# Packed values and second scores on head-sized tiles of TensorE's array, first scaled sums on ScalarE

**Trace summary.** How to read it: one execution, slowest core, us unless ns; L and a number is a source line. 1 busy time by engine, 2 the same in 40 slices (tenths; PEclk the granted TensorE clock), 3 DMA queues, 4 the chain that set the end, 5 groups by cost and what they waited for, 6 DMA issues and landing times.

```text
span 1100.6 us, 15178 instructions
## 1 busy us (share of the span) xinstructions
PE 1089.3 (99%) x6087; PEld 910.1 (83%) x6087; DVE 656.1 (60%) x1245; ACT 377.2 (34%) x803; POOL 1.6 (0%) x7
## 2 busy tenths in 40 slices
PE   7999999999999999999999999999999999999998
PEld 5677888888887978888888888888988888898887
DVE  6888444443453444435344364677867868777676
ACT  3323222132131222222123133444535545444353
POOL 0000000000000000000000000000000000000000
PEclk9999999999999999999999999999999999999999
DMA  9531111011010020020010020001000000000111
GB/s 353 185 143 40 39 39 40 1 40 39 2 46 32 1 77 1 3 77 1 1 39 1 1 77 1 1 20 39 20 20 19 20 20 19 20 1 1 60 55 58
DMA packets 16020, 45.30 MB, mean 41 GB/s; under 512 B 1232, under 2 KB 1488, under 8 KB 14544
## 3 DMA queue, kind: packets, MB, share of 16 engines
q1 hardware_dynamic: 15952, 44.34, 11.4%
HBM read 39.62 MB, written 4.72 MB: 40 GB/s over the span
## 4 chain that ended last, share of the span: by engine, by line
PE 97%; DVE 2%; issue 0%; ACT 0%; POOLq 0%; POOL 0%; DVEq 0%; ACTq 0%
PE bank L628 12%; PE bank L630 12%; PE bank L629 12%; PE bank L614 6%; PE bank L616 6%; PE bank L615 6%; PE bank L739 6%; PE bank L732 6%; PE bank L730 6%; PE bank L731 6%; PE bank L741 6%; PE bank L740 6%; PE bank L555 3%; PE bank L508 1%; PE bank L483 1%; PE bank L675 1%
## 5 line engine op out<-in xcount | busy, mean ns | idle before, releaser
L628 PE MATMUL bank<-down_hi,part_hi 128*128 128x512 f32 x504 | 200.3, 397 | 0.0
L903 ACT ACTIVATE part_hi<-bank 128x288 fp32r<-128x288 f32 (+1 forms) x280 | 95.3, 361 | 303.4 <-PE bank L616 303.4
L630 PE MATMUL bank<-down_hi,part_lo 128*128 128x512 f32 x504 | 196.6, 390 | 0.0
L629 PE MATMUL bank<-down_lo,part_hi 128*128 128x512 f32 x504 | 196.2, 389 | 0.0
L1215 DVE SCALAR_TENSOR_TENSOR acc<-bank,pn,acc 128x512 f32<-128x512 f32 x126 | 87.5, 750 | 115.0 <-PE bank L630 115.0
L614 PE MATMUL bank<-a_hi,wp_hi 128*128 128x288 f32 (+2 forms) x512 | 152.7, 298 | 0.8 <-DVE a_lo L1067 0.8
L616 PE MATMUL bank<-a_hi,wp_lo 128*128 128x288 f32 (+2 forms) x512 | 151.9, 297 | 0.0
L615 PE MATMUL bank<-a_lo,wp_hi 128*128 128x288 f32 (+2 forms) x512 | 151.7, 296 | 0.0
L1204 DVE SCALAR_TENSOR_TENSOR part_lo<-bank,part_hi 128x288 fp32r<-128x288 f32 (+1 forms) x280 | 106.1, 396 | 75.9 <-ACT part_hi L903 75.8
L628 PEld LDWEIGHTS bank<-down_hi,part_hi 128*128 128x128 f32 x504 | 94.6, 188 | 39.3 <-issue 21.8
L730 PE MATMUL bank<-x_turned,up_hi 128*128 (+2 forms) x320 | 117.8, 368 | 0.0
(11 more groups left out here) (95 smaller groups left out, 1401.7 us busy)
## 6 DMA issues: line engine op xcount, KB each, us to landing
stage<-weights SPq DMA_DIRECT2D x32, 512.0 KB, 3.9
raw_up<-weights SPq DMA_DIRECT2D x8, 1024.0 KB, 5.0
qT<-q_t SPq DMA_DIRECT2D x4, 1152.0 KB, 7.0
vS<-v_s SPq DMA_DIRECT2D x4, 1024.0 KB, 6.1
kT<-k_t SPq DMA_DIRECT2D x3, 1152.0 KB, 7.9
out<-acc SPq DMA_DIRECT2D x3, 1024.0 KB, 4.3
out<-acc SPq DMA_DIRECT2D x6, 256.0 KB, 2.3
kT<-k_t SPq DMA_DIRECT2D x2, 576.0 KB, 4.3
```

What stands on the lines that cost most here:

```text
L628: nc.tensor.matmul(to, s_hi, w_hi, start=(f == 0), stop=False)
L629: nc.tensor.matmul(to, s_hi, w_lo, start=False, stop=False)
L630: mm = nc.tensor.matmul(to, s_lo, w_hi, start=False, stop=(f == SLICES - 1))
```

**Timings so far.**

- median of 3 runs: 1102.64 us (1102.61 to 1103.16)
- profiled execution: 1102.41 us, span 1100.6 us
- TensorE matmul busy: 1089.3 us (99%)
- VectorE busy: 656.1 us (60%)
- ScalarE busy: 377.2 us (34%)
- granted TensorE clock: full (1.00) over the span
- TensorE's share of the chain that ended last: 97%

**Computes.**

```python
# q, k, v: (4, 8, 576, 64); p: (4, 8, 32, 64)
def sm_attn(qq, kk, vv):
    s = scale * np.matmul(qq, kk.transpose(0, 1, 3, 2))
    s = s - np.max(s, axis=-1, keepdims=True)
    a = np.exp(s)
    a = a / (np.sum(a, axis=-1, keepdims=True) + 1e-09)
    return np.matmul(a, vv)
p_packed = sm_attn(p, k, v)
out = sm_attn(q, p_packed, p_packed)
x = out.transpose(0, 2, 1, 3).reshape(2304, 512)
# experts: w1 (4, 512, 1024), w2 (4, 1024, 512), probabilities normalised per token
out += p[:, e:e + 1] * (np.maximum(x @ w1[e], 0.0) @ w2[e])      # for each expert e
# then: w_in (512, 2048), w_out (2048, 512)
h = x @ w_in
return (h - np.tanh(h)) @ w_out
```

**Modification.** Five things change. The packed values are multiplied head by head: each of four column strips of the array takes the 32 packed rows of one head and only the 64 value columns of that head, where a matmul before took a pair of heads and 128 columns and a mask (own_head) removed what belonged to the other head. Turning them uses four matmuls against the identity that write the result to both halves of the partitions. The second scores are formed head by head on tiles of 64 rows and 32 columns, with each of the two key tiles in a PSUM bank of its own. The first group's scaled sums go from VectorE to ScalarE. The slots are in a new order, batch 3 begins three slots later, and batch 0's weight product comes before its last second scores.

```diff
@@ -47,7 +47,7 @@
 
 
 
-FIRST_SLOT = {1: -2, 2: 13, 3: 28}
+FIRST_SLOT = {1: -2, 2: 13, 3: 31}
 DOWN_LAG = 2
 ROW_STEP = 17
 PACKED_STEPS = (GROUP_STEPS - 4, GROUP_STEPS - 2)
@@ -184,8 +184,7 @@
         wp_hi = [sb(f"wp_hi{b}", "x", zone[b] + 2 * a2b, [P, KEY_TILES, GROUP_F], F32R) for b in range(BATCH)]
         wp_lo = [sb(f"wp_lo{b}", "x", zone[b] + 2 * a2b + wpb, [P, KEY_TILES, GROUP_F], F32R) for b in range(BATCH)]
         a2T = [sb(f"a2T{i}", "x", i * 2 * UT * 4, [P, 2, UT]) for i in range(2)]
-        own_head = sb("own_head", "x", 2 * 2 * UT * 4, [P, 3 * HEAD_DIM])
-        assert 2 * 2 * UT * 4 + 3 * HEAD_DIM * 4 <= scratch
+        assert 2 * 2 * UT * 4 <= scratch
 
 
         pp_t = sb("pp_t", "w1", 0, [P, BATCH, PAIRS, PAIR_KEYS])
@@ -210,7 +209,7 @@
         p_diag = sb("p_diag", "hidden", o, [P, BATCH * PAIRS, PAIR_KEYS])
         o += BATCH * PAIRS * PAIR_KEYS * 4
         ppb = PAIRS * PAIR_KEYS * 4
-        pp = [sb(f"pp{i}", "hidden", o + i * ppb, [P, 2, P]) for i in range(2)]
+        pp = [sb(f"pp{i}", "hidden", o + i * ppb, [P, 2, HEAD_DIM]) for i in range(2)]
         assert o + 2 * ppb <= (2 * SLICES + 5) * hb
         raw_up = [sb(f"raw_up{i}", "w0", i * wb, [P, KD, GROUP_F]) for i in range(2)]
 
@@ -223,7 +222,7 @@
         REST_BANK = [0, 4]
         PP_BANK = [(6, 1), (5, 3)]
         PPT_BANK = [7, 5]
-        S2_BANK = [(0, 1, 2), (4, 4, 4)]
+        S2_BANK = [((0, 1), (3, 4), (0, 1)), ((3, 4), (3, 4), (3, 4))]
         WP_BANK = [(6, 7), (3, 5)]
         WP_NEXT_BANK = [(3, 5), (4, 3)]
         FIRST_H_BANK, H_BANK, WP_LATER_BANK = 6, 5, MAIN_BLOCKS
@@ -471,6 +470,8 @@
                 else:
                     pe.wait_ge(k_loaded, 16 * (b + 1))
                     pe.wait_ge(p_ready, 3 if b >= 1 else 2)
+                if b == 1 and g == 0:
+                    pe.wait_ge(s2_turned, 2)
                 if b >= 1 and g == 1:
                     pe.wait_ge(exp1_done, 2 * b + 1)
                 if b >= 2 and g == 0:
@@ -502,47 +503,59 @@
                 mm.then_inc(a1_turned, 1)
 
             def packed(b):
-                def gather(pair, c):
-                    g, hh = pair // 2, pair % 2
+                def gather(g, c):
                     at_chunk = g * KEY_CHUNKS + c if c < KEY_CHUNKS else 2 * KEY_CHUNKS + g
-                    return nc.tensor.matmul(bank[64 * hh:64 * hh + 64, PP_BANK[min(b, 1)][g], 0:P],
-                                            a1T[:, at_chunk, 64 * hh:64 * hh + 64],
-                                            vS[min(b, 1)][:, c, pair * P:(pair + 1) * P],
-                                            start=(c == 0), stop=(c == KEY_CHUNKS))
+                    for quarter in range(4):
+                        pair = 2 * g + quarter // 2
+                        first = pair * P + head_rows(pair, quarter).start
+                        mm = nc.tensor.matmul(bank[quarter * PACK:(quarter + 1) * PACK, PP_BANK[min(b, 1)][g], 0:HEAD_DIM],
+                                              a1T[:, at_chunk, quarter * PACK:(quarter + 1) * PACK],
+                                              vS[min(b, 1)][:, c, first:first + HEAD_DIM],
+                                              start=(c == 0), stop=(c == KEY_CHUNKS))
+                    return mm
 
                 pe.wait_ge(v_loaded, 32 * (b + 1))
                 if b == 0:
                     pe.wait_ge(pads_ready, 1)
                 pe.wait_ge(a1T_act, 2 * b + 1)
-                for pair in range(2):
-                    for c in range(KEY_CHUNKS):
-                        gather(pair, c)
+                for c in range(KEY_CHUNKS):
+                    gather(0, c)
                 pe.wait_ge(a1T_dve, b + 1)
-                for pair in range(2, PAIRS):
-                    for c in range(KEY_CHUNKS):
-                        gather(pair, c)
+                for c in range(KEY_CHUNKS):
+                    gather(1, c)
                 pe.wait_ge(a1T_act, 2 * b + 2)
-                for pair in range(PAIRS):
-                    mm = gather(pair, KEY_CHUNKS)
+                for g in range(2):
+                    mm = gather(g, KEY_CHUNKS)
                 mm.then_inc(packed_done, 1)
 
             def turn_packed(b):
                 pe.wait_ge(pp_ready, b + 1)
                 for g in range(2):
-                    mm = nc.tensor.transpose(bank[:, PPT_BANK[min(b, 1)], 256 + g * P:256 + (g + 1) * P],
-                                             pp[b % 2][:, g, :], ident[:])
+                    for half in range(2):
+                        mm = nc.tensor.matmul(bank[64 * half:64 * half + 64, PPT_BANK[min(b, 1)],
+                                                   256 + g * P:256 + (g + 1) * P],
+                                              pp[b % 2][:, g, :], ident[:], start=True, stop=True)
                 mm.then_inc(pp_turned, 1)
 
             def scores2(b, u):
                 if u == 0:
                     pe.wait_ge(q_loaded, 16 * (b + 1))
                     pe.wait_ge(ppt_ready, b + 1)
+                    if b >= 1:
+                        pe.wait_ge(wp_split, KEY_TILES * product_index(0, b) + 1)
                 elif b >= 1:
                     pe.wait_ge(s2_turned, UNITS * b + u)
-                for pair in range(PAIRS):
-                    mm = nc.tensor.matmul(
-                        bank[rows_of(b, pair), S2_BANK[min(b, 1)][u], (pair // 2) * UT:(pair // 2 + 1) * UT],
-                        pp_t[:, b, pair, :], qT[min(b, 1)][:, pair, u * UT:(u + 1) * UT], start=True, stop=True)
+                elif u == 2:
+                    pe.wait_ge(s2_turned, 1)
+                for quarter in range(4):
+                    for g in range(KEY_TILES):
+                        pair = 2 * g + (quarter // 2 ^ b % 2)
+                        rows = head_rows(pair, quarter)
+                        keys = slice(quarter % 2 * PACK, quarter % 2 * PACK + PACK)
+                        mm = nc.tensor.matmul(
+                            bank[quarter * PACK:(quarter + 1) * PACK, S2_BANK[min(b, 1)][u][g], 0:UT],
+                            pp_t[rows, b, pair, keys], qT[min(b, 1)][rows, pair, u * UT:(u + 1) * UT],
+                            start=True, stop=True)
                 mm.then_inc(s2_done, 1)
 
             def weight_product(par, b, banks):
@@ -568,9 +581,11 @@
                     packed(b)
                 if i == 6:
                     turn_packed(b)
-                if i == 8:
+                if i == 7:
+                    pe.wait_ge(ppt_ready, b + 1)
+                    weight_product(0, b, WP_BANK[1])
+                if i == 9:
                     scores2(b, 0)
-                    weight_product(0, b, WP_BANK[1])
                 if i == 10:
                     scores2(b, 1)
                 if i == 14:
@@ -597,11 +612,12 @@
             keep_busy(4)
             scores2(0, 0)
             scores2(0, 1)
+            pe.wait_ge(up_loaded, 16)
+            weight_product(0, 0, WP_BANK[0])
             scores2(0, 2)
+            keep_busy(6)
             scores1(1, 0)
             keep_busy(6)
-            pe.wait_ge(up_loaded, 16)
-            weight_product(0, 0, WP_BANK[0])
             scores1(1, 1)
             pe.wait_ge(a2T_ready, 2)
             keep_busy(6)
@@ -635,6 +651,7 @@
                 tile, f = step // SLICES, step % SLICES
                 if step == 0:
                     pe.wait_ge(row_split, SLICES)
+                    pe.wait_ge(s2_turned, UNITS)
                 pe.wait_ge(h_split, step + 1)
                 for j in range(BLOCKS):
                     if f == 0 and tile > 0:
@@ -827,21 +844,21 @@
             def attention_slot(b, i):
                 if i == 2:
                     exp1(b, 0)
+                    exp1(b, 1)
                 if i == 3:
-                    exp1(b, 1)
                     copy_a1T(b)
-                if i == 7:
+                if i == 8:
                     product_high(0, b, WP_BANK[1])
-                if i == 8:
+                if i == 9:
                     exp2(b, 0)
-                if i == 12:
+                if i == 13:
                     a2_high(b, 0)
-                if i == 16:
                     exp2(b, 1)
+                if i == 17:
                     exp2(b, 2)
-                if i == 19:
+                if i == 20:
                     a2_high(b, 1)
-                if i == 20:
+                if i == 22:
                     a2_high(b, 2)
 
             def attention(slot):
@@ -877,20 +894,32 @@
             for i in range(STAGES):
                 down_high(0, i)
 
+            def first_sums(tile):
+                if tile == 0:
+                    act.wait_ge(prob_step, 4)
+                for j in range(BLOCKS):
+                    i = tile * BLOCKS + j
+                    act.wait_ge(block_done, i + 1)
+                    nc.scalar.activation(acc[:, i, :], bank[:, j, :], ACT.Copy,
+                                         scale=prob[:, i, 0:1]).then_inc(block_added, 1)
+
```

(65 more changed lines are left out.)

**Predicted.** TensorE was taken to bound the first phase, VectorE close behind, and a serial chain the time before 28 us. 5.4 - 0.9 + 0.3 + 0.7 = 5.5 us, plus some 0.6 for gaps, gave 1096.5 us, range 1092.0 to 1101.5.

**Outcome.** The edit hardly moved the run time (-0.4%).

| | before | after |
|---|---|---|
| median, device us | 1102.99 (1102.61 to 1103.16, 6 runs) | 1098.22 (1098.06 to 1099.35, 6 runs) |
| ratio, 95% interval | | 0.996 (0.995 to 0.997) |
| profiled execution: span | 1100.6 | 1096.4 |
| TensorE matmul busy | 1089.3 | 1081.8 |
| VectorE / ScalarE busy | 656.1 / 377.2 | 642.4 / 389.9 |

The kernel is 4.8 us faster, inside the range of the forecast, 1.7 us short of its centre. The two profiled executions differ by 4.2 us; the one of the kernel before, at 1102.41 us, was quicker than its median.

What follows compares the result with a forecast made beforehand.

Steps and rivals of the forecast that it cites:

- the sign: Whole kernel: faster by over 0.2% at 0.84, within 0.2% at 0.09, slower at 0.07.
- small tiles work side by side: Weight product's 16 instructions of 512 columns on 64x32 tiles take 1.08 us, so eight tiles run side by side.
- 25 ns an instruction: Packed values on TensorE: 80 half-width instructions at 25 ns, 2.0 us a batch instead of 3.0, 1.0 us less.
- The strongest way to the other side: Packed values keep 75 ns an instruction: 3.0 us more a batch, kernel near 1109 us; slower overall given 0.07.
- the milder one: New order on VectorE and ScalarE holds up the halves of the hidden values; no size or own chance given.
- The second scores: TensorE, eight tiles instead of two: 0.5 us a call instead of 0.83, 0.3 us less, over nine calls.
- Turning by eight matmuls: Turning the packed values on TensorE, eight instructions for two: 0.1 us more a batch in batches 1 to 3.
- waiting in batch 1: VectorE nearly full around batch 1, so about 0.9 us of the 5.4 us TensorE saving turns into waiting.
- the moved sums: Scaled sums leave VectorE for ScalarE, only after the full stretch around batch 1: perhaps 0.3 us gained.
- removed TensorE gaps: TensorE gaps taken away by the change: some 0.6 us more gained.
- The lead-in: Before 28 us: batch 0's chain 1.3 us shorter, but batch 1's keys arrive at 20.15 us; about 0.7 us gained.

**Why the prediction was right on the sign and 1.7 us too hopeful.**

**The main cause, as forecast: small tiles work side by side.** The kernel got 4.8 us faster mainly because the small matmuls of the attention take less of a TensorE that is full in the first phase. Between the first up matmul and the second weight group the packed values fell from 8.74 to 3.82 us and the second scores from 7.27 to 4.47. With the packed values and their transposes alone put back into the changed kernel it took 1101.31 us, 3.1 us more, and reached the second weight group 3.01 us later. No run put the second scores back, so their 2.80 us are shown as work saved, not as time gained. The forecast had read from the weight product that eight tiles run together (16 instructions of 512 columns in 1.08 us), and that carried over. The Trainium skill, "TensorEngine Tiling (Array Packing)", Key Properties, says that different tiles can load weights and multiply in parallel. The trace agrees: 80 instructions on four column strips took 1.32 us.

**The packed values were under-estimated.** The forecast took 25 ns an instruction, 2.0 us a batch; they start 16 ns apart (1.32 us by 80). The saving is 1.64 us a batch, not 1.0. The strongest way to the other side, that an instruction keeps its 75 ns whatever its width, did not happen. Nor did the milder one, that the new order holds up the halves of the hidden values: no wait of TensorE in the first phase is for them. The second scores were sized right: 0.3 us a call expected, 2.80 us over nine measured.

**What tiles cost around them was under-estimated.** Turning by eight matmuls instead of two transposes was put at 0.1 us a batch and cost 0.37 (1.11 over three). And the up and down matmuls, which the change does not touch, take 1.02 us more in the first phase, a term that the sum lacked. 0.30 us of it are the down matmuls: after a batch of small ones the first large matmul is followed by the next about 0.1 us later than between large ones (30.35 to 30.63 us against 28.47 to 28.65), and the change has three more such places, 24 instead of 21: down matmuls behind second scores. The Trainium skill, "TensorEngine Tiling (Array Packing)", Key Properties, also says that changing the tiling mode drains TensorE. No run here shows that this is the cause, since the kernel before has most of that delay behind whole-array transposes too (0.32 us instead of 0.23):

```profile
88.44 0.38 PE L532 MATMUL bank<-ident,pp 128*128 128x128 f32 x2
88.57 0.48 PE L628 MATMUL bank<-down_hi,first_hi 128*128 128x512 f32 x1
88.89 0.39 PE L629 MATMUL bank<-down_lo,first_hi 128*128 128x512 f32 x1
```

The other 0.72 us are spread over the up matmuls: in the mean they follow each other after 0.186 us instead of 0.181, and those of 192 columns after 0.116 instead of 0.112. Why is open.

**TensorE's idle time was forecast to stay as it was and rose by 2.31 us.** This is the step that failed most. The forecast took 0.9 us off for waiting in batch 1, and gave 0.3 back for the moved sums and 0.6 more for "removed TensorE gaps". That VectorE is nearly full around batch 1 it had read rightly; the size was wrong, and there were hardly gaps to remove (1.62 us in the whole stretch). After the change VectorE is busy 4.93 of the 5 us from 30 to 35 us, so a shorter TensorE only meets its results sooner. TensorE waited 0.51 us for the scaled packed values, 1.35 for the turned ones and 0.90 for the low part of the weight product. Exchanging two pieces of VectorE's work only moved the wait from 1.35 to 0.53 us and the next from 0.90 to 2.82 us, and the kernel took 1100.05 us.

**The packed values alone, without the new order, bought nothing that can be measured** (1102.4 us), for two reasons. The wait for their scaled values was 2.34 us instead of 0.63, which takes the saving of batch 1. And the granted clock fell behind it: from the first up matmul to the end of batch 1's attention that kernel took 24.65 us; with 16 idle transposes put into the gap, and the clock full, it took 22.57 us, and the kernel before took 22.55. The fall of the clock is worth 2.1 us there, more than the 1.8 us that batches 2 and 3 gained. The forecast had no term for the clock; in the changed kernel's profile it was full.

**The move of the sums was worth seven times its price in the forecast.** It was put at 0.3 us, since VectorE is busy only 48.05 of 60 us behind 60 us. With the sums back on VectorE the kernel took 1100.37 us, 2.15 us more. A share of busy time does not tell it: nine sums of together 6.2 us, in sets of three, stood in VectorE's order ahead of results that TensorE needed, and it idled 2.68 us instead of 0.64 in the stretch of batches 2 and 3. The sums moved alone, with the old order, were not run; nor were the weight product's new place and batch 3's later start.

**The lead-in gave 0.42 us, not 0.7, and its first limit was another.** Only the keys of batch 1 had been named. In the changed kernel:

```profile
12.15 0.77 PE L600 MATMUL bank<-ident 128*128 128x128 f32 x5
...
13.37 0.47 DVE L1039 TENSOR_SCALAR pp<-bank,r 128x64 f32<-128x64 f32 x2
...
20.25 1.20 PE L484 MATMUL bank<-kT,p_diag 128*64 128x288 f32 x8 [2.11 <-DMA kT<-k_t]
...
21.51 0.76 DVE L1017 TENSOR_REDUCE m<-bank 128x1 f32<-128x576 f32 x1
```

TensorE is through with the packed values at 12.15 us, where its idle transposes begin, but VectorE scales them at 13.37 (13.84 before), because normalising the expert probabilities stands first in its order. What got through then met the keys at 20.25 us. With the scaling put ahead of the probabilities, the keys loaded ahead of the weights and batch 0's weight product back in its old place, the first up matmul started at 26.75 instead of 27.83 us; the three were changed together.

**The sum, put right.** -4.92 - 2.80 + 1.11 + 1.02 + 2.31 is -3.28 us in the first phase, which was 3.26 us shorter; with 0.42 us of the lead-in and 0.5 us behind the first phase, which stays unexplained, it is the 4.2 us by which the profiled spans differ. The forecast's terms add up to 6.1 us for first phase and lead-in, which brought 3.7. That the result is so near is in part luck: the packed values brought 1.9 us more than their term, turning, up and down matmuls and idle time took 4.1 us more than theirs, the lead-in brought 0.3 us less, and 0.5 us behind the first phase that nobody forecast, with 0.6 us between profiled executions and medians, made 4.8 of it.

**What to carry to other kernels.**

When a full engine's work is made shorter, look for the engine that feeds it in that very stage: here 9.1 us less TensorE work bought 4.8 us, and the largest part on its own bought nothing that could be measured, by a wait on VectorE and by the clock that fell behind it. Judge work on a partly free engine by what stands behind it in program order, not by the engine's busy share: nine sums, 6.2 us on an engine with a fifth of its time free, cost 2.2 us. Before calling a part worthless, look at the granted clock of the run that says so: the same stretch took 24.65 us at a clock that fell and 22.57 us at a full one.

**What the runs showed of the hardware that was not expected.**

The granted clock can take what a shorter kernel gives. Behind TensorE gaps of 2.34 and 0.61 us in batch 1 it fell to 0.50 between 35 and 40 us, and a weight product took 1.96 us instead of 1.09; with 16 idle transposes in the gap it stayed at 1.00 there. The Trainium skill, "TensorE: Matmul & The Clock Gate", Part 1, says that the slow state is the default and that activity releases the clock; this pair of runs agrees. The fall is not the same in every execution: the ten runs with the packed values alone had mean clocks of 0.995 to 0.998, and the two quickest, 1100.96 and 1101.33 us, were among those at 0.998, while the six at 0.997 took 1102.31 to 1102.70. Of six runs of the changed kernel one had 0.998 and took 1099.35 us, the others 1.000 and 1098.06 to 1098.30.

It fell in variants of the changed kernel too, behind shorter gaps: with the sums on VectorE, after waits of 0.51 and 1.35 us, it was 0.66 from 35 to 40 us, while the changed kernel's own profile, with waits of 0.51, 1.35 and 0.90 us, shows 1.00.

Matmuls of 64 columns on four column strips of the array start 16 ns apart (80 in 1.32 us).
